# The last two experts' second-layer logits placed in token order by one-hot matmuls, with an earlier reload and another order of splits

**Trace summary.** The page is one execution under the profiler, slowest core; times in us unless marked ns, Lnnn a source line. Parts: engine busy times, 40 slices in busy tenths (PEclk is TensorE's granted clock), DMA queues, the critical chain, the costliest instruction groups (busy, mean ns, idle before and its releaser), DMA issues.

```text
span 394.5 us, 7407 instructions
## 1 busy us (share of the span) xinstructions
PE 375.5 (95%) x2840; PEld 339.2 (86%) x2840; DVE 261.3 (66%) x473; ACT 171.0 (43%) x217; POOL 82.9 (21%) x70
## 2 busy tenths in 40 slices
PE   3999999889999999999998899999999999999994
PEld 3888888778999899989986789898989899898983
DVE  2876876764999889889569545766473645747350
ACT  2354453514334433443351535654464554437410
POOL 1010000150433244322313351502122040010101
PEclk9999999999999999999999999999999999999999
DMA  8999999679999999999600389965676475430100
GB/s 274 357 375 380 382 343 401 204 261 404 390 387 390 390 391 375 356 366 330 233 5 2 107 289 381 371 210 199 220 243 215 164 290 187 148 147 2 51 2 35
DMA packets 57266, 101.17 MB, mean 256 GB/s; under 512 B 7684, under 2 KB 19844, under 8 KB 57104
## 3 DMA queue, kind: packets, MB, share of 16 engines
q1 hardware_dynamic: 48032, 86.05, 61.1%
q0 software_dynamic: 4128, 11.04, 7.8%
q10 hardware_dynamic: 5072, 3.61, 2.8%
HBM read 89.58 MB, written 12.68 MB: 259 GB/s over the span
## 4 chain that ended last, share of the span: by engine, by line
PE 87%; DVE 4%; DMA 3%; issue 3%; ACT 2%; POOL 0%; SPq 0%; POOLq 0%; ACTq 0%; DVEq 0%
PE ps_h L1329 38%; PE ps_y L1364 28%; PE ps_s L1196 3%; PE ps_u L1208 3%; PE ps_o L1229 3%; PE ps_r L1242 3%; PE ps_y L1376 3%; PE ps_t L1298 3%; PE ps_o L1221 2%; DMA xg<-x_rows,slot_id 2%; DMA table<-in_consts 1%; DVE slots L897 1%; DVE w_lo L969 1%; ACT w_hi L712 0%; PE ps_e L1289 0%
## 5 line engine op out<-in xcount | busy, mean ns | idle before, releaser
L969 DVE TENSOR_TENSOR w_lo<-raw,w_hi 128x2048 fp32r<-128x2048 f32 x47 | 106.9, 2287 | 29.8 <-ACT w_hi L712 29.7
L712 ACT CAST w_hi<-raw 128x2048 fp32r<-128x2048 f32 x48 | 90.6, 1902 | 7.0 <-PE ps_y L1364 6.1
L1329 PE MATMUL ps_h<-x_f,raw 128*128 128x128 f32 x768 | 88.8, 276 | 1.4 <-ACT x_f L717 1.4
L1329 PEld LDWEIGHTS ps_h<-x_f,raw 128*128 128x128 f32 x768 | 87.8, 192 | 2.8 <-issue 1.0
L1364 PE MATMUL ps_y<-w_hi,h_hi 128*128 128x512 f32 x176 | 71.3, 405 | 1.3 <-DVE h_lo L980 1.3
L980 DVE SCALAR_TENSOR_TENSOR h_lo<-ps_h,h_hi 128x512 fp32r<-128x512 f32 x48 | 33.1, 690 | 59.4 <-ACT h_hi L721 59.4
L721 ACT ACTIVATE h_hi<-ps_h 128x512 fp32r<-128x512 f32 x48 | 28.7, 598 | 95.7 <-PE ps_h L1329 95.7
L1364 PE MATMUL ps_y<-w_hi,h_lo 128*128 128x512 f32 x176 | 69.0, 392 | 0.0
L1364 PE MATMUL ps_y<-w_lo,h_hi 128*128 128x512 f32 x176 | 68.6, 390 | 0.0
L519 POOL DMA_INDIRECT xg<-x_rows,slot_id x22 | 31.0, 1408 | 139.2 <-issue 58.6
L1364 PEld LDWEIGHTS ps_y<-w_hi,h_lo 128*128 128x128 f32 x176 | 33.0, 188 | 7.3
(11 more groups left out here) (162 smaller groups left out, 397.7 us busy)
## 6 DMA issues: line engine op xcount, KB each, us to landing
raw<-in_moe_w SPq DMA_DIRECT2D x64, 1024.0 KB, 7.2
q_t<-in_q_cols SPq DMA_DIRECT2D x16, 192.0 KB, 5.9
k_t<-in_k_cols SPq DMA_DIRECT2D x16, 192.0 KB, 6.4
x_rows<-rows ACTq DMA_DIRECT2D x8, 384.0 KB, 7.5
out<-zero SPq DMA_DIRECT2D x1, 3072.0 KB, 13.3
k_in<-in_k_rows SPq DMA_DIRECT2D x15, 192.0 KB, 6.8
v_in<-in_v_rows SPq DMA_DIRECT2D x15, 192.0 KB, 6.8
w_wide<-w_next SPq DMA_DIRECT2D x1, 2048.0 KB, 15.6
```

The lines of the kernel that those rows point to most:

```text
L712: nc.scalar.copy(w_hi[c], raw[:, 4 * job.par + c, :]).then_inc(hi_done[c], 1)
L969: nc.vector.tensor_tensor(w_lo[c], raw[:, 4 * job.par + c, :], w_hi[c].bitcast(F32), ALU.subtract).then_inc(lo_done[c], 1)
L1329: last = pe.matmul(dst, wt[:, kk * QF + fb * P:kk * QF + (fb + 1) * P], xt[:, kk, :], start=(kk == 0 and z == 0), stop=(kk == KD - 1 and z ...
```

**Old kernel.**

- time, median of 3: 396.16 us (396.12 to 397.18)
- profiled execution: 396.36 us, span 394.5 us
- TensorE (PE) busy: 375.5 us, 95%
- VectorE (DVE) busy: 261.3 us, 66%
- ScalarE (ACT) busy: 171.0 us, 43%
- GpSimd (POOL) busy: 82.9 us, 21%
- granted TensorE clock: 1.00 of full speed nearly throughout
- load of a weight chunk, 1 MB: 7.2 us from issue to landing, median of 64
- chain of waits that ended last: PE 87%, DVE 4%, DMA 3%, issue 3%, ACT 2%

**Computes.**

```python
def _moe_ref(x, w_skip, w_gate, w1, w2):          # first layer, 8 experts, x is (1536, 512)
    do_compute = x @ w_skip > 0
    out = x.copy()
    xc = x[do_compute]
    logits = xc @ w_gate
    e_idx = np.argmax(logits, axis=1)
    # gate_w: the softmax probability of the chosen expert
    for e in range(E):
        mask = e_idx == e
        h = np.maximum(xc[mask] @ w1[e], 0.0)
        y[mask] = gate_w[mask, None] * (h @ w2[e])
    out[do_compute] = xc + y
    return out

def _moe2_ref(x, w_gate, w1, w2, capacity):       # second layer, on the first one's output
    logits = x @ w_gate                           # "next logits" in the kernel
    expert_idx = np.argmax(logits, axis=1)
    # tokens of an expert in token order, at most `capacity`; gate_w as above
    h = np.maximum(np.einsum('ecd,edf->ecf', disp, w1), 0.0)
    y = np.einsum('ecf,efd->ecd', h, w2)
    out[i] = gate_w[i] * y[expert_idx[i], pos[i]] # zero where not kept
```

**Modification.** Six things. Each of the last two first-layer jobs (6 and 7) keeps its logits in SBUF, cut into three bf16 parts; 12 one-hot matmuls each (24 in all) put them in token order into PSUM, and VectorE adds the parts to `logits2`. The one-hot rows come from token numbers found at the start (`last_rows`), built during jobs 3 and 4 (`last_slots`). The load of `logits2` is sent when the rows of jobs 0 to 5 are stored, between the weights of job 8 and those of job 9, and the rows of jobs 6 and 7 are masked out of it (`find_others`, `keep_others`). GpSimd's split of chunk 3 of job 9 goes to VectorE. On VectorE `late_choose`, `late_ranks` and `late_place` and the splits around them stand in another order, and TensorE's count and map come half a job sooner. Chunk 0 of job 12 is split during job 11.

```diff
--- before.py
+++ after.py
@@ -93,8 +93,10 @@
 IDLE_AT = (G + 1) * E
 PASS_AT = IDLE_AT + (G + 1) * SPLIT
 LAST_AT = 64
-LOGITS_AT = 256
-BODY_STEPS = 66
+LATE_AT = 96
+NP = 3
+LATE = 2
+BODY_STEPS = 85
 
 
 def program(nc, q_cols, k_cols, k_rows, v_rows, w_route, moe_w1, moe_w2, moe2_w1, moe2_w2, capacity, consts, out):
@@ -181,6 +183,9 @@
         carried2_g = sb("carried2_g", [P, G, NV - NID, E], BF16)
         ps_g = ps("ps_g", [P, 512], ctx)
 
+        def last_hot(i, g):
+            return slots1[:, g, i * P:(i + 1) * P]
+
         def const(name, a=0, b=None):
             lo, hi = _COLS[name]
             held_in, at = (table, 0) if lo < NTABLE else (small, NTABLE)
@@ -230,6 +235,11 @@
         w_turned = sb("w_turned", [E, DM])
         next_lg = sb("next_lg", [P, 2, E])
         y_f = sb("y_f", [P, KD, P])
+        last_at = sb("last_at", [P, LATE])
+        last_off = sb("last_off", [P, LATE, G])
+        last_parts = sb("last_parts", [P, LATE, NP, E], BF16)
+        last_rest = sb("last_rest", [P, E])
+        others = sb("others", [P, G])
         slots1 = sb("slots1", [P, G, 2 * P], BF16)
         found_id = sb("found_id", [P, 2, E])
         slot_id0 = sb("slot_id0", [P, 1, E], I32)
@@ -327,6 +337,8 @@
         y_turned = sem("y_turned")
         y_f_done = sem("y_f_done")
         last_summed = sem("last_summed")
+        last_ready = sem("last_ready")
+        last_placed = sem("last_placed")
         w_turn = sem("w_turn")
         w_copied = sem("w_copied")
         w_stored = sem("w_stored")
@@ -473,6 +485,12 @@
                     sp.wait_ge(chunk_used[c], job.n + 1)
                     load_chunk(job, c)
 
+                def reload():
+
+                    for a in range(2):
+                        hold(sp, next_free[a], r * 64 + 48)
+                    sp.dma_start(logits2[:], next_rows.rearrange("(g p) e -> p g e", p=P)).then_inc(lg2_in, 16)
+
                 for m in range(8):
                     if m < WEIGHTS_DURING:
                         sp.wait_ge(o_done, FIRST_WEIGHTS + m)
@@ -486,9 +504,8 @@
                 for job in jobs[2:E + SPLIT]:
                     for c in range(4):
                         load_part(job, c)
-                for a in range(2):
-                    hold(sp, next_free[a], r * 64 + 64)
-                sp.dma_start(logits2[:], next_rows.rearrange("(g p) e -> p g e", p=P)).then_inc(lg2_in, 16)
+                    if job.at == E:
+                        reload()
                 for job in jobs[ALONE:]:
                     for c in range(4):
                         load_part(job, c)
@@ -537,6 +554,8 @@
                     in_=yo[:, job.par, 0:DM], in_offset=None,
                     bounds_check=N - 1, oob_is_err=False).then_inc(yo_free[job.par], 16)
                 hold(pool, fin_stored, done)
+                if job.at >= E - LATE:
+                    hold(pool, lg2_in, r * 16 + 16)
                 nc.gpsimd.indirect_dma_start(
                     out=next_rows, out_offset=bass.IndirectOffsetOnAxis(ap=slot_id0[:, 0, job.e:job.e + 1], axis=0),
                     in_=next_lg[:, job.par, :], in_offset=None,
@@ -555,12 +574,6 @@
                     out=out, out_offset=bass.IndirectOffsetOnAxis(ap=slot_id1[:, t, job.e:job.e + 1], axis=0),
                     in_=yo[:, job.par, t * DM:(t + 1) * DM], in_offset=None,
                     bounds_check=N - 1, oob_is_err=False).then_inc(yo_free[job.par], 16)
-
-            def split_w2(job):
-
-                hold(pool, hi_done[3], job.n + 1)
-                nc.gpsimd.tensor_tensor(w_lo[3], raw[:, 4 * job.par + 3, :], w_hi[3].bitcast(F32),
-                                        ALU.subtract).then_inc(lo_done[3], 1)
 
             pool.wait_ge(zero_row, 16)
             pool.wait_ge(out_cleared, 16)
@@ -584,8 +597,6 @@
                     elif ahead < E + SPLIT:
                         gather_idle(jobs[ahead])
                     scatter_first(job, r * E + (job.at + 1))
-
-                split_w2(jobs[E + 1])
                 hold(pool, ids_ready[1], r + 1)
                 for a in range(2):
                     hold(pool, yo_free[a], r * 176 + 64)
@@ -784,10 +795,13 @@
                             copy_y()
                         if nxt.at == E + 1:
                             exp_late()
+                        if nxt.at == ALONE - 1:
+                            split(jobs[ALONE], 0)
                         relu(nxt, 0)
                         relu(nxt, 1)
                     else:
-                        split(nxt, 0)
+                        if nxt.at > ALONE:
+                            split(nxt, 0)
                         split(nxt, 1)
                         copy_x(nxt)
                         split(nxt, 2)
@@ -1001,11 +1015,56 @@
                 if e == E - 1:
                     last.then_inc(fin_stored, 1)
 
-            def last_logits(job):
+            def last_rows(chain):
+
+                found = ps_e[:, 0:NID * E].rearrange("p (v e) -> p v e", v=NID)
+                chain.step(nc.vector.tensor_copy(last_at[:], found[:, 0, E - LATE:]))
+                chain.step(nc.vector.tensor_tensor(last_at[:], last_at[:], found[:, 1, E - LATE:], ALU.add))
+
+            def last_slots(i, chain):
+
+                at = const("ids").rearrange("p (g v) -> p g v", v=NID)[:, :, 1]
+                chain.step(nc.vector.tensor_scalar(last_off[:, i], at, -1.0, last_at[:, i:i + 1], ALU.mult, ALU.add))
+                for g in range(G):
+                    nc.vector.tensor_scalar(last_hot(i, g), iota_b[:, 0:P], last_off[:, i, g:g + 1], None, ALU.is_equal)
+
+            def find_others(chain):
+
+                chain.step(nc.vector.tensor_tensor(others[:], hot_b[:, :, E - 2], hot_b[:, :, E - 1], ALU.add))
+                chain.step(nc.vector.scalar_tensor_tensor(out=others[:], in0=rank[:], scalar=float(P), in1=others[:],
+                                                          op0=ALU.is_lt, op1=ALU.mult))
+                chain.step(nc.vector.scalar_tensor_tensor(out=others[:], in0=rank[:], scalar=0.0, in1=others[:],
+                                                          op0=ALU.is_ge, op1=ALU.mult))
+                chain.step(nc.vector.tensor_scalar(others[:], others[:], -1.0, 1.0, ALU.mult, ALU.add))
+
+            def keep_others(chain):
+
+                dve.wait_ge(lg2_in, r * 16 + 16)
+                chain.put(nc.vector.tensor_tensor(logits2[:], logits2[:], over_e(others[:]), ALU.mult))
+
+            def cut_logits(job, chain):
+
+                i, lg = job.at - (E - LATE), next_lg[:, job.par, :]
+                chain.step(nc.vector.tensor_copy(last_parts[:, i, 0], lg))
+                chain.put(nc.vector.tensor_tensor(last_parts[:, i, 1], lg, last_parts[:, i, 0], ALU.subtract))
+                chain.put(nc.vector.tensor_tensor(last_rest[:], lg, last_parts[:, i, 0], ALU.subtract))
+                chain.done()
+                nc.vector.tensor_tensor(last_parts[:, i, 2], last_rest[:], last_parts[:, i, 1], ALU.subtract).then_inc(last_ready, 1)
+
+            def last_logits(job, chain):
 
                 dve.wait_ge(next_free[job.par], r * 64 + 16 * (job.at // 2))
                 dve.wait_ge(last_summed, r + 1)
-                nc.vector.tensor_copy(next_lg[:, job.par, :], ps_e[:, LOGITS_AT:LOGITS_AT + E]).then_inc(fin_stored, 1)
+                chain.step(nc.vector.tensor_copy(next_lg[:, job.par, :], ps_t[:, KD * P:KD * P + E]))
+                dve.sem_inc(fin_stored, 1)
+                cut_logits(job, chain)
+
+            def add_last(chain):
+
+                dve.wait_ge(last_placed, r + 1)
+                part = ps_e[:, LATE_AT:LATE_AT + G * NP * E].rearrange("p (g v e) -> p g v e", g=G, v=NP)
+                for v in range(NP):
+                    chain.step(nc.vector.tensor_tensor(logits2[:], logits2[:], part[:, :, v], ALU.add))
 
             def this_pass(chain):
 
@@ -1052,7 +1111,6 @@
 
             def late_choose(chain):
 
-                dve.wait_ge(lg2_in, r * 16 + 16)
                 choose_all(logits2[:], chain, shifted[1])
                 chain.step(nc.vector.tensor_tensor(hot10[:, :, SPLIT:], repeat(const("turned_expert"), 1, G), over_e(tmp2[:]), ALU.is_equal))
                 nc.vector.tensor_tensor(hot10[:, :, 0:SPLIT], hot10[:, :, E:], idle_out[:], ALU.mult).then_inc(hot_ready[1], 1)
@@ -1110,6 +1168,7 @@
                 chain = Chain(dve, body_link, r, BODY_STEPS)
                 dve.wait_ge(slots_mapped[0], r + 1)
                 find_ids(1, slot_id0, ids_ready[0], chain)
+                last_rows(chain)
                 gate_parts(gate, chain)
                 carry_gates(carried_g, hot_b[:], gates_carried[0])
                 dve.wait_ge(gates_mapped[0], r + 1)
@@ -1134,32 +1193,52 @@
                         idle_gates(chain)
                     elif this.at == 2:
                         idle_place(chain)
+                    elif this.at == 3:
+                        last_slots(0, chain)
```

(59 more changed lines are left out.)

**Effect.** Faster: a run takes 0.64% less time than it did.

The changed kernel took 393.84 us (median of 6 runs, 393.60 to 394.46), the kernel before beside it 396.52 us (6 runs, 395.56 to 397.18). The ratio is 0.9936 with a 95% interval of 0.9918 to 0.9953: faster by 0.5 to 0.8%. Forecast were 393.6 us and faster.

The account below looks back on a forecast made before the run. TensorE is busy almost without a break from 100 to 350 us, so only its idle time moves the total. 396.16 - 3.7 (waits removed) + 1.1 (additions) = 393.6 us, range 392.2 to 395.3.

Parts of the forecast that it names:

- Three waits: Late work: TensorE's waits for h_lo (1.3), slots (0.6) and gathered rows (1.0), hung on GpSimd's split, go: 2.9 us.
- The wait for x_lo: First two-block expert (job 12): splitting chunk 0 one job sooner removes TensorE's 0.8 us wait.
- The additions: Added cost, 1.1 us in the sum: 0.76 us for 24 small matmuls and about 0.35 us for the last y.
- the 24 added matmuls: TensorE: 24 small matmuls cost 0.76 us, priced by the map of like form.
- a late y: VectorE after expert 6: cutting and masking of about 1.3 us where 0.98 was idle delays last y about 0.35 us.
- The 24 slot comparisons: VectorE: they fall where it idles 1.8 us a job, and lag there is caught up.
- The removal: Stretch of the change: the four waits of TensorE go, together 3.7 us.
- The strongest rival: Reload in the full weight queue lands after 190 us, not near 183; TensorE stands about 5 us: 398.5 us; slower 0.07.

Follow-up runs that it names:

- logits part: Changed kernel with chunk 3 of job 9 split by GpSimd again and chunk 0 of job 12 split in its own job: 394.43 us, ratio 0.9945.

**Why the prediction was right.**

It said 393.6 us and faster; measured were 393.84 us against 396.52 before, ratio 0.9936 (0.9918 to 0.9953).

**The main cause.** TensorE is the bound, and the change closes four waits in the late stretch, from the last first-layer job to the first two-block job. That stretch fell from 71.92 to 68.10 us. In the kernel before GpSimd split a weight chunk from 205.66 to 210.18 us, just as VectorE ranked the tokens; a VectorE operation on 12 columns with both inputs in SBUF took 4.35 us instead of 0.17, and two of the waits came from it, for h_lo (the low part of the split hidden values) and for the slots (the one-hot rows of the map from slots to tokens), 1.9 us together. The wait for the gathered rows, 1.0 us, came with the place of the map and of the work ahead of it, half a job later in the kernel before; the one for x_lo (the low part of job 12's split inputs), 0.8 us, with the late split of job 12's first chunk. The Trainium skill's page "SBUF — State Buffer", section "Who interferes with whom", has a rule for the first: a VectorE instruction with two SBUF inputs contends with a GpSimd instruction that reads SBUF, the ports that they share are an exclusive lock, and issue order decides who is blocked, while a VectorE instruction with at most one SBUF input, outside the 2-port modes, is not touched. By that rule, the traces agree: the operation with two SBUF inputs started 0.2 us behind GpSimd's split and ended with it, and in another run, with GpSimd's split beside it, the one with an input in PSUM kept its 0.69 us.

**Three waits, put at 1.3 + 0.6 + 1.0 us: right in sum, wrong in one cause.** The prediction hung all three on GpSimd's split and added the sooner logits as help. With that split alone moved to VectorE, the waits for h_lo and slots were gone, but the one for the gathered rows stayed at 1.1 us; the kernel took 395.25 us against 396.09 (ratio 0.9972, 0.9946 to 0.9997). The gather did come 1.9 us sooner, counted from the start of the late stretch, but TensorE came to the transposes of those rows as much sooner. So the third wait did not hang on the split, and the sum was right only because the change holds the cure for it too. With the logits part and its order of work alone, and GpSimd's split left where it was, all three waits were gone, and the kernel took 394.43 against 396.19 us (0.9945, 0.9921 to 0.9968): the ranks were then done before GpSimd began. In the whole change either cures the h_lo and slots waits; putting the split back on GpSimd cost nothing (393.33 us, late stretch 68.09 against 68.10). For the wait for rows, map and gather have to come half a job earlier. That this needs the sooner logits is argued, not shown. With the split alone moved, the ranks were ready 16.1 us into the late stretch and the slots take 2.4 us behind them, 18.5 at best in that order of work, while the changed kernel's map runs at 15.9; but no run had the new order without the sooner logits.

**The wait for x_lo, put at 0.8 us: right, worth a little more.** Undoing only the early split of job 12's first chunk lengthened the late stretch from 68.10 to 69.15 us, by 1.05. That chunk's move and the GpSimd split's, without any change to the logits, gave 393.76 us against 396.09: by the median as fast as the whole change, by its late stretch (68.86 us) 0.76 us slower.

**The additions, put at 1.1 us: too high.** The prediction priced the 24 added matmuls at 0.76 us, by a map of 24 that ran right behind a wait. The chain of waits gives that map 0.78 us in the kernel before:

```profile
214.05 0.78 PE ps_e L1289 x24
```

In the changed kernel it waits for nothing and takes 0.59, and the added dozens 0.29 each, 0.58 us:

```profile
193.57 0.29 PE ps_e L1503 x12
...
196.63 0.29 PE ps_e L1503 x12
...
207.15 0.59 PE ps_e L1368 x24
```

It priced 0.35 us for a late y, since cutting and masking would overrun VectorE's idle 0.98 us. They ran from 187.21 to 188.03 us, 0.8 instead of the 1.3 assumed, and ended before ScalarE's half of the next chunk, at 188.08; jobs 0 to 7 and the way to that y took 109.16 us, before 109.17. So this term was 0. The 24 slot comparisons took 2.3 us in each of two jobs, where VectorE idled 1.8, and the same 109.16 us show that the lag was caught up, as forecast.

**The removal was mis-sized the other way.** In the late stretch the four waits listed 1.26 + 0.64 + 1.01 + 0.80 = 3.7 us of idle time, but the stretch fell by 3.82 us though it holds 0.58 us of added matmuls: 4.4 us were gained. A row shows idle time from the modelled end of a matmul, and output matmuls listed with 0.39 us start 0.23 us apart. So a wait costs about 0.16 us more than its row says, 0.65 us for four; that is an estimate. The map's 0.78 us behind a wait and 0.59 without one, a difference of 0.19, speak for it. The one wait that a run brought back by itself, for x_lo, is listed with 0.80 us and lengthened the stretch by 1.05, so the way of the difference is borne out and its size is not.

**What the sum left out, and is open.** It had no term for the start. The trace of the changed kernel reached its first transpose of gathered rows 1.19 us later than that of before (81.96 against 80.77); seven traces of this study spread from 80.48 to 82.28. In the changed kernel's the ids were written 0.4 us later, and the gather then had to wait for the store of x_rows, which landed at 77.35 us, 1.0 us after them. That store is issued by unchanged code, and the gather waited for it in the trace with only GpSimd's split moved as well. The change does add two VectorE operations behind the ids, and TensorE waits 0.3 us for the gate values that come after them, but only ahead of its 1.3 us wait for the gathered rows.

By medians all six altered kernels gained 0.7 to 1.1 us less than their late stretches did, the two without the logits part as well. For the changed kernel that is clear of noise (1.9 to 3.3 us gained by the interval of its ratio, 3.82 in the stretch); for each of the others the interval reaches its stretch gain. The clock has a part in it that the trace of the changed kernel doesn't show, since it was at 1.00: of the executions of the three kernels that split job 12's first chunk early, 14 of 30 list a mean clock of 0.993 or less, of the three altered ones that don't 2 of 28, and of the kernel before 4 of 44. With both splits moved those executions had a median of 394.32 us against 393.01 for those at 0.998 or more, with only the split back on GpSimd 395.47 against 392.53. Where in the kernel the clock fell there, and why, no trace shows; how the shortfall divides between start and clock stays open.

So the forecast of 393.6 was nearer than its terms: a stretch gain 1.2 us larger than the sum had, and about as much lost outside it. That the two cancel is luck.

**The strongest rival, a late reload, did not come.** The reload was feared to land after 190 us in a queue full of weights, and hoped for near 183. It was issued at 180.6, landed at about 185.6 and was first needed at 187.8: 2 us to spare.

**What to carry to other kernels.**

Before a slow chain is shortened, look for an operation in it that takes many times what its like take, and for what another engine does in those microseconds: here moving one helper's work gave half of the late stretch's gain, 1.9 of 3.8 us, once the time lost to the clock is taken out. Two changes that cure the same waits don't add up, so measure each alone. A wait need not belong to the slow operation ahead of it: the one for rows stayed when that was gone. And where medians of single parts can't be told apart, landmarks on the bound engine can: in traces at the full clock the same stretch came out equal to a few hundredths of a microsecond. They say nothing of what is lost outside the stretch.

**What was not expected of the hardware.**

The granted clock fell behind short waits of TensorE. In the kernel with only GpSimd's split moved, TensorE waited 1.1 us for the gathered rows and 0.7 us for x_f, and the clock was then 0.61 and 0.53 of full speed from 220 to 224 us, near the lower of its two levels, 1.2 of 2.4 GHz. In the run of the logits part alone it fell behind a wait of 1.8 us for the first gathered rows and 0.8 us for x_f:

```profile
84.00:86.00 2.00, 2.00 (x12) 2.00 (x12) 1.76 (x11) 0.28 (x1) 1.38 (x2) 0.50 0.96 312
86.00:88.00 2.00, 2.00 (x13) 2.00 (x13) 0.08 (x1) 0.00 (x0) 0.00 (x0) 0.64 0.93 318
```

Each cost 1.6 us, against waits of 1.8 and 2.6 us. It isn't certain to happen: the kernel before had waits of 1.0 and 0.7 us at the same place as the first, the changed kernel waits of 1.3 and 0.8 us at the same place as the second, and the clock of both stayed at 1.00 there. Nor does closing waits keep it away: mean clocks of 0.993 or less were more frequent in the changed kernel and the two others that split job 12's first chunk early, 14 of 30 executions, than in the kernel before, 4 of 44. What brings them about is open.
